# First pair's loads on two queues, head B's queries in three parts, fewer warming transposes, in an attention and two-MLP kernel

**Profile.** One profiled execution on the slowest core, in us unless ns is written; L12 is line 12 of the kernel. 1 busy time (PEld: TensorE's weight loads), 2 busy tenths in 40 slices (PEclk: granted clock), 3 DMA queues, 4 the chain that ended last, 5 costly groups with the idle time before them and its releaser, 6 DMA issues.

```text
span 632.1 us, 13002 instructions
## 1 busy us (share of the span) xinstructions
PE 621.8 (98%) x5236; PEld 560.4 (89%) x5236; DVE 439.2 (69%) x878; ACT 314.5 (50%) x595; POOL 245.5 (39%) x202
## 2 busy tenths in 40 slices
PE   7999999999999999999999999999999999999997
PEld 7867767677767789999999999999999999999997
DVE  4788888888888466734433343349999988888886
ACT  3677776777778634212111033345555645445552
POOL 3876877878779479600000026755100000000000
PEclk9999999999999999999999999999999999999999
DMA  6834426334321024400000003321000100001001
GB/s 201 252 105 146 107 84 188 78 114 135 90 81 68 34 101 181 153 2 2 1 0 1 1 29 111 128 114 53 2 1 1 51 1 1 2 1 51 0 2 50
DMA packets 16365, 42.97 MB, mean 68 GB/s; under 512 B 1841, under 2 KB 3377, under 8 KB 16305
## 3 DMA queue, kind: packets, MB, share of 16 engines
q1 hardware_dynamic: 16304, 42.15, 20.7%
HBM read 31.52 MB, written 2.36 MB: 54 GB/s over the span
## 4 chain that ended last, share of the span: by engine, by line
PE 91%; DVE 5%; DMA 1%; issue 1%; POOL 1%; ACT 1%; SPq 0%; DVEq 0%; POOLq 0%; ACTq 0%
PE ps L761 30%; PE ps L790 28%; PE ps L738 13%; PE ps L704 11%; PE ps L720 8%; DVE numer L608 1%; DMA q_first<-in_q_dram 1%; PE ps L668 1%; DVE numer L606 1%; DVE expo L624 1%; DVE denom L621 1%; DVE g_lo L614 1%; DVE numer L627 0%; DVE g_raw L630 0%; DVE x_lo L636 0%
## 5 line engine op out<-in xcount | busy, mean ns | idle before, releaser
L761 PE MATMUL ps<-x_hi,w_st 128*128 128x384 f32 x768 | 213.3, 339 | 0.0
L790 PE MATMUL ps<-g_hi,w_st 128*128 128x384 f32 x768 | 210.6, 335 | 1.8 <-DVE x_lo L636 1.2
L348 POOL TENSOR_TENSOR w_st<-w_raw,w_st 128x512 fp32r<-128x512 f32 x64 | 89.6, 1426 | 141.5 <-ACT w_st L428 141.5
L790 PEld LDWEIGHTS ps<-g_hi,w_st 128*128 128x128 f32 x768 | 140.0, 188 | 2.7 <-issue 1.5
L761 PEld LDWEIGHTS ps<-x_hi,w_st 128*128 128x128 f32 x768 | 140.5, 188 | 0.9 <-issue 0.7
L761 PE MATMUL ps<-x_lo,w_st 128*128 128x384 f32 x384 | 129.9, 338 | 0.0
L790 PE MATMUL ps<-g_lo,w_st 128*128 128x384 f32 x384 | 128.6, 335 | 0.0
L342 POOL TENSOR_SCALAR prob<-prob,recip 128x1152 f32<-128x1152 f32 x72 | 88.6, 1231 | 43.5 <-DVE recip L557 42.6
L539 DVE TENSOR_SCALAR_CACHE_REDUCE prob<-ps 128x1152 f32<-128x1152 f32 x72 | 97.7, 1357 | 8.8 <-PE ps L704 8.3
L587 DVE TENSOR_TENSOR g_raw<-ps,g_raw 128x384 f32<-128x384 f32 x48 | 26.6, 554 | 102.6 <-ACT g_raw L452 102.6
L398 ACT ACTIVATE prob<-prob,negmax 128x1152 f32<-128x1152 f32 x72 | 91.4, 1270 | 5.1 <-DVE prob L539 5.1
(11 more groups left out here) (52 smaller groups left out, 578.6 us busy)
## 6 DMA issues: line engine op xcount, KB each, us to landing
w_raw<-in_w_dram SPq DMA_DIRECT2D x32, 512.0 KB, 3.5
q_st<-q_raw SPq DMA_DIRECT2D x28, 288.0 KB, 5.0
k_raw<-in_k_dram SPq DMA_DIRECT2D x16, 288.0 KB, 3.2
v_all<-in_v_dram SPq DMA_DIRECT2D x16, 288.0 KB, 4.0
q_raw<-in_q_dram SPq DMA_DIRECT2D x7, 576.0 KB, 3.6
out_dram<-y_out SPq DMA_DIRECT2D x12, 192.0 KB, 2.0
q_raw<-in_q_dram SPq DMA_DIRECT2D x2, 288.0 KB, 4.6
q_first<-in_q_dram SPq DMA_DIRECT2D x2, 288.0 KB, 6.3
```

The source lines that it names most:

```text
L348: pool.tensor_tensor(w_slot(1, u % NF, c.start, c.stop), w_raw[:, u % NR, c], w_slot(0, u % NF, c.start, c.stop).bitcast(F32), ALU.subtrac ...
L761: last = pe.matmul(up_bank(u), w_slot(a, ft, kt * P, kt * P + P), (x_hi, x_lo)[b][:, kt, tokens(bk)], start=(kt == 0 and n == 0), stop=(kt ...
L790: last = pe.matmul(down_bank(dt), w_slot(a, ft, DM + dt * P, DM + dt * P + P), (g_hi, g_lo)[b][:, u % NG, :], start=(ft == 0 and n == 0), ...
```

**Starting point.**

- time, median of 3 (lowest, highest): 634.36 us (634.35, 634.68)
- time of the profiled execution: 633.87 us
- its span in the profile: 632.1 us
- TensorE matmul busy: 621.8 us, 98%
- VectorE busy: 439.2 us, 69%
- ScalarE busy: 314.5 us, 50%
- GpSimd busy: 245.5 us, 39%
- granted TensorE clock: 0.999 of full

**Computes.**

```python
def _attn_ref(q, k, v):                       # each (2, 8, 1152, 64)
    q_pool = q.reshape(B, H, S // factor, factor, D).mean(axis=3)
    scores = scale * np.matmul(q_pool, k.transpose(0, 1, 3, 2))
    scores = scores - np.max(scores, axis=-1, keepdims=True)
    attn = np.exp(scores)
    attn = attn / (np.sum(attn, axis=-1, keepdims=True) + 1e-09)
    return np.matmul(attn, v)

h = x @ w_in;  x = np.maximum(0.01 * h, h) @ w_out            # first MLP, 512 -> 2048 -> 512
h = x @ w_in;  out = (h * np.tanh(softplus(h))) @ w_out       # second MLP
```

**Modification.** The first pair's loads are issued by two engines: the sync queue loads only head A's queries, in two column parts (columns 0 to 127, then 128 to 575), twice each, for the two halves of the partitions; the scalar engine's queue loads the keys of both heads and then head B's queries. VectorE and ScalarE work on the first query part before the keys, GpSimd sums and splits head B's queries in three column parts (128, 384 and 64 columns), and tiles 2, 3 and 4 wait for one part each. GpSimd's work for the second pair begins two tiles later. Of the 36 warming transposes 24 are left.

```diff
--- before.py
+++ after.py
@@ -102,7 +102,7 @@
 
         consts, zeroed, ident_zero, ident_ready = sem("consts"), sem("zeroed"), sem("ident_zero"), sem("ident_ready")
         k_in, q_in, v_in = [sem("k_in0"), sem("k_in1")], sem("q_in"), [sem(f"v_in{j}") for j in range(4)]
-        q_twice = [sem(f"q_twice{j}") for j in range(4)]
+        q_twice = [sem(f"q_twice{j}") for j in range(6)]
         q_moved = [sem(f"q_moved{j}") for j in range(4)]
         w_in = [sem(f"w_in{j}") for j in range(NR)]
         k_first_hi, k_first_lo = sem("k_first_hi"), sem("k_first_lo")
@@ -189,6 +189,8 @@
 
         FIRST = [slice(0, P), slice(P, NQ)]
 
+        FIRST_B = [slice(D, D + P), slice(D + P, NQ), slice(0, D)]
+
         def w_slot(part, ft, a, b):
             return w_st[:, ft, part, a:b]
 
@@ -209,13 +211,9 @@
         @block.sync
         def _(sp):
 
-            qB = q_first[:, :, :]
-            sp.dma_start(k_raw[:, 0, :], k[0, 0]).then_inc(k_in[0], 16)
-            sp.dma_start(q_raw[0:D, :, :], q[0, 0:D]).then_inc(q_twice[0], 16)
-            sp.dma_start(q_raw[D:P, :, :], q[0, 0:D]).then_inc(q_twice[1], 16)
-            sp.dma_start(k_raw[:, 1, :], k[0, 1]).then_inc(k_in[1], 16)
-            sp.dma_start(qB[0:D], q[0, D:P]).then_inc(q_twice[2], 16)
-            sp.dma_start(qB[D:P], q[0, D:P]).then_inc(q_twice[3], 16)
+            for part, c in enumerate(FIRST):
+                for half in range(2):
+                    sp.dma_start(q_raw[half * D:half * D + D, :, c], q[0, 0:D, :, c]).then_inc(q_twice[2 * part + half], 16)
 
             def load_v(head):
                 if head >= 4:
@@ -286,17 +284,18 @@
             pool.affine_select(out=ident[:, :], in_=ident[:, :], compare_op=ALU.not_equal, fill=1.0,
                                base=0, pattern=[[-1, P]], channel_multiplier=1).then_inc(ident_ready, 1)
 
-            def first_pair_B():
-
-                raw = q_first[:, :, :]
-                c = slice(NQ + GAP, QW)
-                pool.wait_ge(q_twice[2], 16)
-                pool.wait_ge(q_twice[3], 16)
-                pool.tensor_tensor(raw[:, 0, :], raw[:, 0, :], raw[:, 1, :], ALU.add).then_inc(qB_sum, 1)
-                pool.wait_ge(qB_sum, 1)
-                pool.tensor_scalar(q_st[:, 0, 0, c], raw[:, 0, :], 1.0, 1.0, ALU.mult, ALU.mult).then_inc(qB_hi, 1)
-                pool.wait_ge(qB_hi, 1)
-                pool.tensor_tensor(q_st[:, 0, 1, c], raw[:, 0, :], q_st[:, 0, 0, c].bitcast(F32), ALU.subtract)\
+            def first_pair_B(part):
+
+                c = FIRST_B[part]
+                to = slice(NQ + GAP + c.start, NQ + GAP + c.stop)
+                if part == 0:
+                    pool.wait_ge(q_twice[4], 16)
+                    pool.wait_ge(q_twice[5], 16)
+                pool.tensor_tensor(q_first[:, 0, c], q_first[:, 0, c], q_first[:, 1, c], ALU.add).then_inc(qB_sum, 1)
+                pool.wait_ge(qB_sum, part + 1)
+                pool.tensor_scalar(q_st[:, 0, 0, to], q_first[:, 0, c], 1.0, 1.0, ALU.mult, ALU.mult).then_inc(qB_hi, 1)
+                pool.wait_ge(qB_hi, part + 1)
+                pool.tensor_tensor(q_st[:, 0, 1, to], q_first[:, 0, c], q_st[:, 0, 0, to].bitcast(F32), ALU.subtract)\
                     .then_inc(qB_lo, 1)
 
             def sum_q(n):
@@ -348,25 +347,27 @@
                 pool.tensor_tensor(w_slot(1, u % NF, c.start, c.stop), w_raw[:, u % NR, c],
                                    w_slot(0, u % NF, c.start, c.stop).bitcast(F32), ALU.subtract).then_inc(w_lo_done, 1)
 
-            first_pair_B()
+            for part in range(3):
+                first_pair_B(part)
             for step in range(TILES + 2):
                 n, t = divmod(step, PT)
                 if 0 <= step - 2 < TILES:
                     normalise(step - 2)
                 if n + 1 < NPAIR:
-                    if t == 0:
+                    turn = t - 2 if n == 0 else t
+                    if turn == 0:
                         sum_q(n + 1)
-                    if t == 1:
+                    if turn == 1:
                         hi_of_q(n + 1)
-                    if t == 2:
+                    if turn == 2:
                         lo_of_q(n + 1)
-                    if t == 3:
+                    if turn == 3:
                         hi_of_k(n + 1, 0)
-                    if t == 4:
+                    if turn == 4:
                         lo_of_k(n + 1, 0)
-                    if t == 5:
+                    if turn == 5:
                         hi_of_k(n + 1, 1)
-                    if t == 6:
+                    if turn == 6:
                         lo_of_k(n + 1, 1)
                 if n == NPAIR - 1 and t < 2 * FIRST_W:
                     split_w_lo(t // 2, t % 2)
@@ -381,7 +382,11 @@
 
         @block.scalar
         def _(act):
+            act.dma_start(k_raw[:, 0, :], k[0, 0]).then_inc(k_in[0], 16)
             act.preload_act_table_set("natural_log_exp_and_others")
+            act.dma_start(k_raw[:, 1, :], k[0, 1]).then_inc(k_in[1], 16)
+            for half in range(2):
+                act.dma_start(q_first[half * D:half * D + D], q[0, D:P]).then_inc(q_twice[4 + half], 16)
 
             def first_k_hi(hh):
                 act.wait_ge(k_in[hh], 16)
@@ -414,7 +419,7 @@
             def split_w_hi(u):
                 act.wait_ge(w_in[u % NR], 16 * (u // NR + 1))
                 if u < FIRST_W:
-                    act.wait_ge(qB_lo, 1)
+                    act.wait_ge(qB_lo, 3)
                     act.wait_ge(k_split, 4 * (NPAIR - 1))
                     act.wait_ge(scores_ready, PT * (NPAIR - 1))
                     for j in range(4):
@@ -427,8 +432,8 @@
                     act.wait_ge(down_done, (NB - 1) * NF + u - NF + 1)
                 act.copy(w_slot(0, u % NF, 0, FW), w_raw[:, u % NR, :]).then_inc(w_hi_done, 1)
 
+            first_q_hi(0)
             first_k_hi(0)
-            first_q_hi(0)
             first_q_hi(1)
             for step in range(STEPS):
                 n, t = divmod(step, PT)
@@ -515,8 +520,8 @@
 
             def first_q_sum(part):
                 c = FIRST[part]
-                dve.wait_ge(q_twice[0], 16)
-                dve.wait_ge(q_twice[1], 16)
+                for half in range(2):
+                    dve.wait_ge(q_twice[2 * part + half], 16)
                 dve.tensor_tensor(q_sum[:, c], q_raw[:, 0, c], q_raw[:, 1, c], ALU.add).then_inc(q_first_sum, 1)
 
             def first_q_lo(part):
@@ -563,10 +568,10 @@
                     dve.wait_ge(x_lo_done, n - 1)
                 dve.tensor_copy(x_sum[:, n % 2, queries], ps[:, 7, 0:GQ]).then_inc(x_added, 1)
 
+            first_q_sum(0)
+            first_q_lo(0)
             first_k_lo(0)
-            first_q_sum(0)
             first_q_sum(1)
-            first_q_lo(0)
             first_q_lo(1)
             for step in range(STEPS):
                 if 0 <= step - LATE < TILES:
@@ -659,7 +664,7 @@
             pe.wait_ge(ident_ready, 1)
             pe.wait_ge(zeroed, 1)
 
-            for _ in range(36):
+            for _ in range(24):
                 pe.transpose(ps[:, 7, 0:P], ident[:, :], ident[:, :])
 
             def keep_warm():
@@ -674,6 +679,8 @@
                 n, t = divmod(tile, PT)
                 if tile == 1:
                     pe.wait_ge(q_first_lo, 2)
+                if tile in (3, 4):
+                    pe.wait_ge(qB_lo, tile - 1)
                 if t == 0:
                     if n == 0:
                         pe.wait_ge(k_first_lo, 1)
```

**Forecast.** Up to tile 2 a serial chain was taken to bound the kernel, with TensorE busy later; tile 2 starting near 12.8 instead of 14.37 gains 1.5 us, kept to the end: 632.8 us, range 631.2 to 634.3, against 634.36 before.

**Effect.** New time over old: 1.0071, so slower.

The changed kernel took 638.82 us (median of 4 runs, 638.29 to 639.38) against 634.36 us before: a ratio of 1.0071 with a 95% interval of 1.0054 to 1.0089, slower by 4.5 us. The forecast was 632.8 us. The profiled execution took 638.85 us, its span grew from 632.1 to 637.0 us.

What follows compares the result with a forecast made beforehand.

Steps and rivals of the forecast that it cites:

- The bound: Up to tile 2 a serial chain, not TensorE at its rate; a head start gained before tile 2 lasts to the end.
- the landing of the second query part: Before the first row maximum: head A's second query part estimated to land at 6.8 us, against 7.06 before.
- the forecast maximum (8.7): VectorE's first row maximum at 8.7 us instead of 9.33; tile 1 and its maximum move up by the same 0.6.
- Tile 0 near 6.1: Tile 0 can start near 6.1 us, by its early small query load and fewer transposes; most of 2.1 us not kept.
- Head B in three parts: Before tile 2: head B's first 128 columns ready near 12.0 us; tile 2 starts near 12.8 instead of 14.37.
- The other side: Scalar queue's loads share the DMA engines; second query part lands at 9 or later; 636.0 us; slower by over 0.2%: 0.05.
- The two-tile delay of the second pair's splits: Within the 636.0 us case: GpSimd's two-tile delay of pair 1's splits holds up tile 9; no separate size given.

**Why the prediction was wrong.**

**The bound.** The forecast held that the first tiles are a serial chain and that a shift there lasts to the end. That was right: the fourth row maximum is 4.06 us late and the span 4.9 us longer.

**The step that failed: the landing of the second query part.** VectorE must sum and split the second part of head A's queries (columns 128 to 575) before it takes the first row maximum. The forecast let this part land at 6.8 us (7.06 before), by an estimate, and so put the first row maximum at 8.7; it landed at 10.8 and the maximum started at 13.20 instead of 9.33, 3.87 us later than before. This is the main cause of the measured outcome: the scalar engine's queue carries the keys and head B's queries at the same time as the sync queue carries head A's, and both take their time from the same 16 DMA engines (39.8% for the sync queue and 55.8% for the scalar queue from 5 to 8 us). Before, the one queue had a useful order, with head B's queries behind head A's. With two queues the keys and head B's queries go beside them, and what is needed first lands last, even behind head B's queries, on which GpSimd started at 10.21 (10.22 before). Moving the same loads, with the same short rows and the same order of work, back to one queue in the order of need gave 634.75 us, ratio 1.0008 to before: the loss is gone. With the load part alone put into the old kernel it took 640.22 us, 6.0 more than before.

Of the 4.5 us between the forecast maximum (8.7) and the measured one (13.20), 4.1 are the landing and 0.4 the work behind it, 2.3 us instead of 1.9. GpSimd was adding head B's queries by then, and VectorE's last subtraction took 1.12 us beside it instead of 0.62. On one queue, where GpSimd had not begun, the same work took 1.79 us.

How far a queue falls behind depends on the size of its rows, too. With head A's queries loaded whole beside the second queue they landed at 8.58, with column parts, in rows of 512 and 1792 bytes, the second part was there at 9.75, 10.56 and 10.89 in three traces. From 3 to 6 us the sync queue moved 0.53 MB with whole rows and 0.20 MB with the column parts. The estimate of 6.8 had let the queries through almost as if they had the engines to themselves, and gave the short rows no handicap. The Trainium skill, page "DMA: Bandwidth & Descriptors", section "Queues, rings and completion order", says that each DMA engine goes round the queues it has work for packet by packet; its section "Issuing engines are not separate DMA queues" says that starting transfers on several engines saves only the time to issue them. The traces agree with the second: from 5 to 8 us the engines moved 228 GB/s in the changed kernel, 258 with two queues and whole rows, and 259 with one queue, before the change as well as with the short rows. They do not test the first, whose packet holds several descriptors while the trace records single rows. They show that the parts with long rows land 1.5 us later than on one queue and those with short rows 2.7 to 3.8.

**Tile 0 near 6.1.** The forecast let tile 0's scores start near 6.1, on an early first part of the queries. They started at 9.15. The second of the two 64 KB loads of that part landed near 7 instead of early, again with the keys beside it (on one queue the part was there at 4.56 and tile 0 started at 6.92). And ScalarE and VectorE, told to take the queries first, left the keys that had landed near 4 and 5 us untouched until 7.63. This did not set the time: the row maximum waited for the second part anyway.

**Head B in three parts.** The forecast counted on the first 128 columns of head B being split near 12.0, so that tile 2 no longer waits for GpSimd. They were ready at 11.84, partly by luck: a quarter to a third of 4.1 us from 10.22 on gives 11.2 to 11.6 and not 12.0, and the three operations took 1.63 us, two fifths. Done alone in the kernel before, GpSimd's part of the change gained 1.1 us (633.03 us, ratio 0.9978), so this term was right in itself. In the changed kernel the late maximum would have hidden the old wait with or without the parts: head B whole would have been split near 14.3, as before, and tile 2's scores started at 17.70. Their larger worth there lies where I had not looked: whole operations on head B beside the late second query part stretched VectorE's two operations by 0.8 and 1.2 us, and without GpSimd's part of the change the kernel with 36 transposes took 640.22 instead of 637.18 us.

**Left out: the clock.** TensorE's waits became 2.9 us before tile 0 and 2.0 before tile 1, and the granted clock fell to 0.50 behind each. The first fall cost nothing, since tile 0's scores were done at 10.96, long before the maximum at 13.20. The second did: from the second to the third row maximum the changed kernel needs 3.63 us; the one with a single queue, whose clock stays at 1.00 there, 2.61. So the clock costs 1.0 us in this execution. From the first to the fourth maximum the kernel before needs 8.65 us, the single-queue one 7.81 (and 7.82 with GpSimd's part alone), which is the old wait for head B gone (0.84), and the changed one 8.84. The sum up to the fourth maximum: 3.87 for the late first maximum, 1.03 for the clock (8.84 less 7.81), less 0.84 for the wait for head B, gives 4.06, as measured. The Trainium skill, page "TensorE: Matmul & The Clock Gate", section "What's actually happening", says that an idle TensorE drops to 1.2 GHz; the rows agree.

Fewer transposes are not the main cause: with 24 of them the kernel before took 634.30 us (ratio 1.0001), and with 36 the changed kernel still took 637.18 us, its clock falling before tile 2 all the same. How much of the 1.6 us between these two times (638.82 and 637.18) is theirs stays open. In two runs with 36 transposes the mean clock was 1.000 and the time still 636.4 and 636.8 us, 2.3 to 2.6 above the kernel before beside them (634.16), so at least that much of the loss is not the clock's.

**The last 0.8 us** are mostly two stops of VectorE, which lengthen the steps to the 11th and the 29th row maximum by 0.41 and 0.37 us. They are in all five traces that have the changed first instructions of VectorE and ScalarE, and in none of the three that have the old ones, whatever GpSimd's order. Their cause was not tried and stays open. They are also about half of the 1.7 us by which the single-queue kernel, which keeps head B's parts (634.75 us), stays above the kernel before with GpSimd's part alone (633.03 us); of the rest the clock may be a part, with a mean of 0.997 or less in five of its ten runs and in none of the other's.

**The other side.** The forecast named the true case, a second part landing at 9 or later because of the shared engines, gave it 636.0 us and gave slower 0.05. Nothing in the trace spoke for so little: the DMA engines were busy 0.87 to 1.07 of their time in every microsecond from 3 to 8 before the change, so whatever was let in beside the queries was likely to be paid by them. Its time was 2.8 us short, as it had neither a landing as late as 10.8 nor the clock. The two-tile delay of the second pair's splits, named beside it, cost nothing: tile 9 started 2.64 us after tile 8, as before.

**What to carry to other kernels.**

When the DMA engines are full, a second issuing queue brings no bandwidth (228 and 258 GB/s against 259 here) and takes away the order: keep urgent loads ahead on one queue. Holding the others back until the urgent ones have landed should serve too, but was not tried. Short rows on the urgent queue make it worse. Before splitting a load so that its front lands early, ask what the next instructions wait for. Here the first row maximum stood behind the last part, and tile 1's scores need that part as well, so an early tile 0 was worth nothing: on one queue it started at 6.92 instead of 8.24, and the first row maximum at 9.54 instead of 9.33.

**What the runs showed of the hardware.**

- Two loads of 64 KB, first in their queue, landed after 3.5 and about 5.5 us beside the keys on the other queue, and after 2.3 and 3.0 us with one queue.
- A VectorE addition or subtraction with two SBUF inputs was held up by a GpSimd one: 1.40 us instead of 0.63 beside one that had begun 0.5 us earlier. The Trainium skill, page "SBUF — State Buffer", section "SBUF: two separate sides", calls the shared port pair an exclusive lock in which whoever starts first holds the other up; the trace agrees, the addition ends 0.48 us after GpSimd's, and the subtraction (1.86 instead of 0.62) 0.47 us after the GpSimd operation that had begun 0.01 us ahead of it. It goes the other way too: with GpSimd's part of the change alone, GpSimd's first addition of 128 columns began 0.13 us after a VectorE subtraction and took 0.95 us instead of 0.46.
- The granted clock fell behind a wait in one trace and not behind one of nearly the same length in another: 2.0 us before tile 1 left it at 1.00 with one queue, and was followed by 0.50 in the changed kernel. Even the kernel before differs from run to run, in 9 of 33 runs at a mean clock of 0.997 instead of 0.999 to 1.000: these took 635.0 to 636.0 us, the others 633.5 to 634.8.
